# A larger grouping of TensorE's work within an attention head

## The chip, the cores and the metric

The kernel runs on one core of one Trainium2 chip. The metric is the device time of one execution in microseconds (us), as the median of several executions. TensorE (PE) does all matrix products and writes them to PSUM, eight banks of 512 fp32 values per partition. VectorE (DVE) and ScalarE (ACT) read PSUM; GpSimd (POOL) works on SBUF alone, and SyncE (SP) issues most DMAs. Each engine runs its own list of instructions in order and waits on semaphores for the others.

## The reference

Three layers follow one another; the change touches the first.

```
scores = scale * q @ k.T                 # 4 x 8 heads, 576 positions, 64 wide
scores = where(block_i >= block_j, scores, -1e9)   # causal by blocks of 64
attn = exp(scores - max(scores)); attn /= sum(attn) + 1e-9
out1 = attn @ v
out2 = top-2 mixture of 8 experts (512 -> 1024 -> 512, relu) on out1
out3 = (h * clip(h + 3, 0, 6) / 6) @ w_out, with h = out2 @ w_in
```

## The kernel before

The 32 heads of the attention run one after another on TensorE, but three heads are in work at any time. The 576 positions of a head are cut into five tiles of 128 (tile 4 has 64). For each head TensorE has these pieces, each a small helper in the PE block:

- `maxima(h, tiles)` (line 1036): rough scores of a tile's queries against all keys up to them, only to find each row's maximum. The five tiles are called M4, M3, M2, M0 and M1 here, by tile number. They share PSUM banks 0 and 1: M4 lies across the middle of both, M3 fills bank 0, M2 and M0 bank 1, and M1 the start of bank 0. So M3 and M2 wait until DVE has reduced M4 (`max_done` at 5h + 1), and M1 waits until DVE has reduced M3 (`max_done` at 5h + 2).
- DVE reduces each tile to minus its row maximum (line 777), always in the order 4, 3, 2, 0, 1. Between the reductions of tile 4 and tile 3 it finishes an earlier head (`head_out`, lines 794 to 802: division of the outputs by the row sums), and after every eighth head also a sum of gate logits over the eight heads (line 807).
- `max_row(h)` (line 1060), called R here: four matmuls that turn the five columns of maxima into one row. It waits until all five reductions of its head are done. ACT then copies the row into `q_aux` (lines 628 and 629, `row_placed`).
- `scores(h, parts)` (lines 1076 and 1077), S0 to S3: the exact scores, transposed, with the maximum subtracted as one more row of the product. S0 waits for `row_placed`. ACT takes the exponential of each part (line 638).
- `outputs(h, tiles)` (line 1093), O0 to O4: exponentials times values, for query tile t over t + 1 key tiles. Each fp32 matmul shows as two records in the trace.
- `v_gates(pair)` (line 1048), V: five fp32 matmuls for the gates, once for every two heads. It too waits until M3 of its head has been reduced, and a DVE copy (line 784) follows.

The order is written out by hand in the loop `for h in range(-2, BH)`. Iteration h holds the outputs of head h, the max row and scores of head h + 1 and the maxima of head h + 2. The order before is M4, R, O0, O1, M3, O2, S0, M2, M0, S1, O3, [V], M1, S2, S3, O4.

Head h + 2 can start only when DMAs have copied its high parts (`copied`, issued by SP, lines 350 and 351). At the start of the program SP issues the copies for head 2 only after POOL has finished some constants (`const_ready`) and after eight small loads of noise (lines 399 and 402); the loads of `q` and `k` for heads 4 and 5 (lines 325 and 327) come behind them. ACT's list holds the work of head 4 (line 617, which needs that load) ahead of the copies of head 1's max row (line 628).

Of the kernel before, what the change touches and what calls it, by code (L numbers as in the profile page):

```python
# [15 lines left out]
def build_attention_moe(nc, q_t, k_t, v, v_t, w_gate, w_noise, noise, w1, w2, w_in, w_out, out):  # L16
# [60 lines left out]
    with ExitStack() as ctx:  # L77
# [193 lines left out]
        def max_view(t):  # L271


            at = {4: 512 - S // 2, 3: 0, 2: 512, 0: 512 + 3 * P, 1: 0}[t]
            return flat[:, at:at + min(P * (t + 1), S)]
# [9 lines left out]
        def ex_at(c, q):  # L285

            return K0_LATE + q - CUT if c == 0 and q >= CUT else K_OFF[c] + q - c * P

        def st_view(h, n, lo, hi):

            at = EXP_PARTS[n][0]
            return bank[:, ST_BANK + (4 * h + n) % 3, lo - at:hi - at]
# [21 lines left out]
        def _(sp):  # L314
# [124 lines left out]

            wait_reg(zeros_ready, 1)  # L440
            _, filled = tile_bounds(sp, E - 1)

            def zero_tile(e):
# [35 lines left out]
        def _(pool):  # L479
# [91 lines left out]
            def gather_tile(t, base):  # L571
# [9 lines left out]
                wait_reg(h_lo, USES * t + SUB)  # L581

            _, total = tile_bounds(pool, E - 1)
            with pool.Fori(0, total) as t:
                gather_tile(t, t * TM)
# [20 lines left out]
        def _(act):  # L606
# [93 lines left out]
            with act.Fori(0, E // 2) as e2:  # L700
                for par in range(2):
                    lo, hi = tile_bounds(act, 2 * e2 + par)
                    with act.Fori(lo, hi) as t:
                        expert_tile(t, par)

            _, total = tile_bounds(act, E - 1)
            for u in range(HEAD_UNITS):
                weights_hi(1, u, total)
# [301 lines left out]
        def _(pe):  # L1010
# [9 lines left out]
            def maxima(h, tiles):  # L1020


                r = h % RING
                for t in tiles:
                    if t == 4:
                        pe.wait_ge(copied[r], 32 * (h // RING) + 32)
                        if h >= 1:
                            pe.wait_ge(max_done, 5 * h)
                            pe.wait_ge(vg_done, (h + 1) // 2)
                    elif t in (2, 3):  # L1030
                        pe.wait_ge(max_done, 5 * h + 1)
                    elif t == 1:
                        pe.wait_ge(max_done, 5 * h + 2)
                    view, w = max_view(t), min(P * (t + 1), S)
                    for c0, c1 in [(0, w)] if t < FULL else [(0, w // 2), (w // 2, w)]:
                        last = t_.matmul(view[:, c0:c1], q_aux[0:MROW, r, t * P:(t + 1) * P],  # L1036
                                         k_aux[0:MROW, r, c0:c1], start=True, stop=True)
                    if t != 2:
                        last.then_inc(max_ready, 1)

            def v_gates(pair):

                pe.wait_ge(vt_loaded[pair % 2], 16 * (pair // 2) + 16)
                pe.wait_ge(max_done, 10 * pair + 2)
                if pair == 0:
                    pe.wait_ge(gate_loaded, 64)
                for t in range(NT):
                    last = t_.matmul(flat[:, VG_AT + t * 2 * G2:VG_AT + t * 2 * G2 + WN],  # L1048
                                     v_tr[pair % 2][:, t * P:(t + 1) * P], gates[:, pair % DC, :],
                                     start=True, stop=True)  # L1050
                last.then_inc(vg_ready, 1)

            def max_row(h):


                pe.wait_ge(max_done, 5 * h + 5)
                if h >= 1:
                    pe.wait_ge(row_placed, h)
                for t in range(FULL):
                    last = t_.matmul(bank[0:MROW + 2, ROW_BANK, t * P:(t + 1) * P], negmax[h % 2][:, t, :],  # L1060
                                     ident_r[:], start=True, stop=True)
                last.then_inc(row_out, 1)

            def scores(h, parts):

                r = h % RING
                for n in parts:
                    if n == 0:
                        pe.wait_ge(lo_done, 2 * h + 2)
                        pe.wait_ge(row_placed, h + 1)  # L1070
                    if 4 * h + n >= 3:
                        pe.wait_ge(exp_done, 4 * h + n - 2)
                    for c, q0, q1 in ST_PIECES[n]:
                        at = ex_at(c, q0)
                        view, keys = st_view(h, n, at, at + q1 - q0), slice(c * P, (c + 1) * P)
                        t_.matmul(view, k_hl[:, r, keys], q_lh[:, r, q0:q1], start=True, stop=False)  # L1076
                        last = t_.matmul(view, k_aux[0:MROW + 1, r, keys], q_aux[0:MROW + 1, r, q0:q1],  # L1077
                                         start=False, stop=True)
                    last.then_inc(st_ready, 1)

            def outputs(h, tiles):

                pair, i = h // 2, h % 2
                for t in tiles:
                    if t == 0:
                        pe.wait_ge(v_loaded[pair % 2], 48 * (pair // 2) + 48)
                        pe.wait_ge(vg_done, pair + 1)
                        if h >= 2:
                            pe.wait_ge(o_done, h - 1)
                    pe.wait_ge(exp_done, 4 * h + (1, 2, 3, 4, 4)[t])  # L1090
                    for c in range(t + 1):
                        at, v_at = ex_at(c, t * P), (i * NT + c) * ON
                        last = t_.matmul(bank[:, O_BANK + i, t * ON:t * ON + WN], ex[h % 2][:, at:at + P],  # L1093
                                         v_all[pair % 2][:, v_at:v_at + WN], start=c == 0, stop=c == t)
                if t == FULL:
                    last.then_inc(pv_ready, 1)
# [3 lines left out]
            pe.wait_ge(rows_placed, 32)  # L1100
            for h in range(-2, BH):
                more, now, out_ = h + 2 < BH, 0 <= h + 1 < BH, h >= 0
                if more:
                    maxima(h + 2, (4,))
                if now:
                    max_row(h + 1)
                if out_:
                    outputs(h, (0, 1))
                if more:
                    maxima(h + 2, (3,))  # L1110
                if out_:
                    outputs(h, (2,))
                if now:
                    scores(h + 1, (0,))
                if more:
                    maxima(h + 2, (2, 0))
                if now:
                    scores(h + 1, (1,))
                if out_:
                    outputs(h, (3,))  # L1120
                if more:
                    if h % 2 == 0:
                        v_gates((h + 2) // 2)
                    maxima(h + 2, (1,))
                if now:
                    scores(h + 1, (2, 3))
                if out_:
                    outputs(h, (4,))


            pe.wait_ge(r_pe, 1)
# [156 lines left out]
```

## Time and profile before

| what | value |
|---|---|
| median of 3 executions | 1246.09 us (1244.62 to 1247.55) |
| the profiled execution: its time / its span | 1245.77 us / 1244.1 us |
| TensorE busy, share of the span | 1135.7 us, 91% |
| VectorE busy | 481.9 us, 39% |
| ScalarE busy | 407.2 us, 33% |
| mean granted TensorE clock | 0.967 of full speed |

Busy time says how long an engine had at least one instruction running. TensorE's matmuls overlap: a record lasts longer than the matmul holds the array, so the cost of a piece is read from the end of the piece before it to its own end. Attention takes about the first 270 us of the span, the routing lies around 270 to 330 us, and the experts and the last layer take the rest.

### The profile page before, as it was taken

To read this page: it belongs to the slowest core of one execution; us is meant where nothing else is said; L and a number is where in the kernel's file an instruction comes from. 1 tells how busy PE (TensorE), PEld (TensorE's weight loads), DVE (VectorE), ACT (ScalarE), POOL (GpSimd) and SP (SyncE) were. 2 spreads that over 40 slices of the span, in tenths; PEclk is the share of its full clock that TensorE was granted. 3 is DMA by queue.
4 is the path that set the end of the run, shared out by engine and by line. 5 is a ranking of instruction groups with operands and counts; after the bars stand their busy time and mean duration, and the time that the engine had idled before them with its cause. 6 is when DMAs were issued, how large, how long until landed. Compare 5 with 4: busy or idle time off the path is not lost.

```text
span 1244.1 us, 17886 instructions
## 1 busy us (share of the span) xinstructions
PE 1135.7 (91%) x6649; PEld 1040.7 (84%) x6650; DVE 481.9 (39%) x894; ACT 407.2 (33%) x755; POOL 219.0 (18%) x200
## 2 busy tenths in 40 slices
PE   2799999962699999999999999849999999999998
PEld 2699999952598989888898989649999999999997
DVE  3255555545234343434333333344333333333322
ACT  2355555530223232323333332323222222222322
POOL 5264646303301010101010101041001010100000
PEclk9999999986699999999999999959999999999999
DMA  8578876500634343434342524251011111010000
GB/s 209 117 177 193 211 175 154 134 20 4 221 118 152 116 150 124 152 110 152 126 157 104 194 96 139 94 169 35 17 43 35 43 34 42 20 39 0 26 1 26
DMA packets 82146, 128.38 MB, mean 103 GB/s; under 512 B 31712, under 2 KB 41008, under 8 KB 82096
## 3 DMA queue, kind: packets, MB, share of 16 engines
q1 hardware_dynamic: 73024, 95.96, 27.2%
q0 software_dynamic: 6768, 21.26, 5.7%
q10 hardware_dynamic: 2304, 10.49, 2.0%
q8 instruction: 32, 0.52, 0.2%
q14 instruction: 18, 0.15, 0.0%
HBM read 86.94 MB, written 30.49 MB: 94 GB/s over the span
## 4 chain that ended last, share of the span: by engine, by line
PE 89%; DVE 3%; DMA 3%; issue 1%; ACT 1%; POOL 1%; SPq 1%; POOLq 0%; ACTq 0%; DVEq 0%
PE bank L1018 23%; PE bank L1017 23%; PE bank L1016 23%; PE bank L1093 9%; PE bank L1036 3%; PE bank L1077 2%; PE bank L1076 2%; PE bank L1048 2%; PE bank L1156 1%; PE bank L1060 1%; PE bank L1213 1%; DMA xg<-x_rows,idx 1%; DMA gb<-y_slots,route_tok 1%; DMA k_raw<-in_k_t 1%; DVE xtl L912 1%
## 5 line engine op out<-in xcount | busy, mean ns | idle before, releaser
L987 DVE SCALAR_TENSOR_TENSOR gg<-tt,bank 128x384 f32<-128x384 f32 x96 | 53.1, 554 | 208.0 <-ACT tt L727 208.0
L777 DVE TENSOR_REDUCE negmax<-bank 128x1 fp32r<-128x576 f32 (+4 forms) x160 | 83.5, 541 | 129.7 <-PE bank L1036 129.7
L1093 PE MATMUL bank<-v_aug,ex 128*128 128x128 f32 x960 | 131.5, 280 | 0.0
L1093 PEld LDWEIGHTS bank<-v_aug,ex 128*128 128x128 f32 x960 | 124.0, 195 | 2.4
L727 ACT ACTIVATE tt<-bank 128x384 f32<-128x384 f32 x96 | 47.2, 492 | 235.7 <-PE bank L1018 235.7
L638 ACT ACTIVATE ex<-bank 128x448 f32<-128x448 f32 (+2 forms) x128 | 60.9, 502 | 81.5 <-PE bank L1077 81.5
L1036 PE MATMUL bank<-k_aux,q_aux 96*128 96x288 f32 (+2 forms) x192 | 61.0, 374 | 28.3 <-DMA q_lh<-q_aux 26.2
L931 DVE SCALAR_TENSOR_TENSOR ht0l<-bank,ht0h 128x320 fp32r<-128x320 f32 x64 | 30.8, 490 | 139.8 <-ACT ht0h L680 139.8
L1016 PE MATMUL bank<-xth,wa 128*128 128x320 f32 x256 | 80.2, 313 | 1.5 <-DVE xtl L912 1.5
L1017 PE MATMUL bank<-xtl,wa 128*128 128x320 f32 x256 | 80.0, 312 | 0.0
L1018 PE MATMUL bank<-xth,wa 128*128 128x320 f32 x256 | 79.8, 312 | 0.0
L1016 PE MATMUL bank<-xth,wb 128*128 128x320 f32 x256 | 79.1, 309 | 0.0
L1017 PE MATMUL bank<-xtl,wb 128*128 128x320 f32 x256 | 79.0, 309 | 0.0
L1018 PE MATMUL bank<-xth,wb 128*128 128x320 f32 x256 | 79.0, 309 | 0.0
L680 ACT ACTIVATE ht0h<-bank 128x320 fp32r<-128x320 f32 x64 | 27.3, 438 | 152.7 <-PE bank L1018 152.7
L931 DVE SCALAR_TENSOR_TENSOR ht1l<-bank,ht1h 128x320 fp32r<-128x320 f32 x64 | 31.4, 490 | 108.4 <-ACT ht1h L680 108.4
L680 ACT ACTIVATE ht1h<-bank 128x320 fp32r<-128x320 f32 x64 | 28.1, 438 | 135.0 <-PE bank L1018 135.0
L573 POOL DMA_DIRECT2D idx<-slot_token x9 | 5.3, 594 | 369.4 <-DVE xtl L912 352.4
L596 POOL DMA_INDIRECT ga<-y_slots,route_tok x18 | 18.1, 1005 | 295.4 <-DVE x L963 237.8
L1016 PE MATMUL bank<-x2t0h,wa 128*128 128x384 f32 x192 | 66.7, 347 | 1.5 <-DVE x2t0l L969 1.5
L1018 PE MATMUL bank<-x2t0h,wa 128*128 128x384 f32 x192 | 65.7, 342 | 0.0
L1017 PE MATMUL bank<-x2t0l,wa 128*128 128x384 f32 x192 | 65.6, 342 | 0.0
(188 smaller groups left out, 2904.1 us busy)
## 6 DMA issues: line engine op xcount, KB each, us to landing
stage<-in_moe_w SPq DMA_DIRECT2D x64, 512.0 KB, 3.4
y_slots<-zeros SPq DMA_DIRECT2D x40, 256.0 KB, 2.4
k_raw<-in_k_t SPq DMA_DIRECT2D x32, 288.0 KB, 5.2
y_slots<-ybuf ACTq DMA_DIRECT2D x8, 768.0 KB, 3.3
q_raw<-in_q_t SPq DMA_DIRECT2D x16, 288.0 KB, 4.0
v_tr<-in_v_t SPq DMA_DIRECT2D x16, 288.0 KB, 5.2
k_aux<-k_hl SPq DMA_DIRECT2D x32, 144.0 KB, 2.6
q_lh<-q_aux SPq DMA_DIRECT2D x32, 144.0 KB, 2.9
```

Source lines behind the costliest of these rows:

```text
L638: a.activation(ex[h % 2][:, lo:hi], st_view(h, n, lo, hi), ACT.Exp, scale=SCALE).then_inc(exp_done, 1)
L680: a.activation(ht[f % 2][0][:, i * HALF:(i + 1) * HALF], bank[:, 5 + (SUB + n) % 3, 0:HALF], ACT.Relu).then_inc(h_hi, 1)
L727: a.activation(tt[:], bank[:, 3 + f % 4, 0:T2], ACT.Relu, bias=0.5, scale=1.0 / 6.0).then_inc(relu_ready, 1)
L777: d.reduce_max(negmax[h % 2][:, at[0], at[1]:at[1] + 1], max_view(t), AX.X, negate=True).then_inc(max_done, 1)
L931: d.scalar_tensor_tensor(out=at[1], in0=bank[:, 5 + (SUB + n) % 3, 0:HALF], scalar=0.0, in1=at[0].bitcast(F32), op0=ALU.max, op1=ALU.subtr ...
L987: d.scalar_tensor_tensor(out=gg[f % 2][:], in0=tt[:], scalar=1.0, in1=bank[:, 3 + f % 4, 0:T2], op0=ALU.min, op1=ALU.mult).then_inc(g_read ...
L1016: t_.matmul(dst, ah, bh, start=start, stop=False)
L1017: t_.matmul(dst, ah, bl, start=False, stop=False)
L1018: return t_.matmul(dst, al, bh, start=False, stop=stop)
L1036: last = t_.matmul(view[:, c0:c1], q_aux[0:MROW, r, t * P:(t + 1) * P], k_aux[0:MROW, r, c0:c1], start=True, stop=True)
L1048: last = t_.matmul(flat[:, VG_AT + t * 2 * G2:VG_AT + t * 2 * G2 + WN], v_tr[pair % 2][:, t * P:(t + 1) * P], gates[:, pair % DC, :], star ...
L1093: last = t_.matmul(bank[:, O_BANK + i, t * ON:t * ON + WN], ex[h % 2][:, at:at + P], v_all[pair % 2][:, v_at:v_at + WN], start=c == 0, sto ...
```

## The change

Only the order of calls in that loop changes. Iteration h now runs O0, O1, R, O2, O3, S0, S1, M4, S2, S3, M3, M2, M0, O4, [V], M1. The calls, their operands, their waits and the lists of the other engines stay as they were.

```
             for h in range(-2, BH):
                 more, now, out_ = h + 2 < BH, 0 <= h + 1 < BH, h >= 0
+                if out_:
+                    outputs(h, (0, 1))
+                if now:
+                    max_row(h + 1)
+                if out_:
+                    outputs(h, (2, 3))
+                if now:
+                    scores(h + 1, (0, 1))
                 if more:
                     maxima(h + 2, (4,))
                 if now:
-                    max_row(h + 1)
+                    scores(h + 1, (2, 3))
+                if more:
+                    maxima(h + 2, (3, 2, 0))
                 if out_:
-                    outputs(h, (0, 1))
-                if more:
-                    maxima(h + 2, (3,))
...
                 if more:
                     if h % 2 == 0:
                         v_gates((h + 2) // 2)
                     maxima(h + 2, (1,))
-                if now:
-                    scores(h + 1, (2, 3))
-                if out_:
-                    outputs(h, (4,))
```

The first place is TensorE's list from M4 to M3. Before, in iteration 0 (L1036 288 wide is M4, 512 wide is M3; L1060 is R, L1093 the outputs, L1076 and L1077 the scores):

```order
L1036 MATMUL bank<-k_aux,q_aux 128x288 [waits vg_done,max_done,copied2]
L1036 MATMUL bank<-k_aux,q_aux 128x288
L1060 MATMUL bank<-ident_r,negmax 98x128 [waits row_placed,max_done]
L1060 MATMUL bank<-ident_r,negmax 98x128 x3
L1093 MATMUL bank<-v_aug,ex 128x128 [waits exp_done,vg_done,v_loaded0]
L1093 MATMUL bank<-v_aug,ex 128x128 [waits exp_done]
L1093 MATMUL bank<-v_aug,ex 128x128
L1036 MATMUL bank<-k_aux,q_aux 128x512 [waits max_done]
```

And now, in iteration 1 (L1036 384 and 128 wide are M2 and M0):

```order
L1036 MATMUL bank<-k_aux,q_aux 128x288 [waits vg_done,max_done,copied3]
L1036 MATMUL bank<-k_aux,q_aux 128x288
L1076 MATMUL bank<-q_lh,k_hl 128x192 [waits exp_done]
L1077 MATMUL bank<-q_aux,k_aux 128x192
L1076 MATMUL bank<-q_lh,k_hl 128x320
L1077 MATMUL bank<-q_aux,k_aux 128x320
L1076 MATMUL bank<-q_lh,k_hl 128x192 [waits exp_done]
L1077 MATMUL bank<-q_aux,k_aux 128x192
L1036 MATMUL bank<-k_aux,q_aux 128x512 [waits max_done]
L1036 MATMUL bank<-k_aux,q_aux 128x384 [waits max_done]
L1036 MATMUL bank<-k_aux,q_aux 128x128
```

Between M4 and the wait of M3 stood R, O0 and O1; now S2 and S3 stand there.

The second place is TensorE's list over V and M1 (L1036 256 wide) to the next R. Before, from V of iteration 0 to M4 of iteration 1, behind which R stands:

```order
L1048 MATMUL bank<-gates,v_tr 128x128 [waits max_done,vt_loaded1]
L1048 MATMUL bank<-gates,v_tr 128x128 x4
L1036 MATMUL bank<-k_aux,q_aux 128x256 [waits max_done]
L1076 MATMUL bank<-q_lh,k_hl 128x192 [waits exp_done]
L1077 MATMUL bank<-q_aux,k_aux 128x192
L1076 MATMUL bank<-q_lh,k_hl 128x320
L1077 MATMUL bank<-q_aux,k_aux 128x320
L1076 MATMUL bank<-q_lh,k_hl 128x192 [waits exp_done]
L1077 MATMUL bank<-q_aux,k_aux 128x192
L1093 MATMUL bank<-v_aug,ex 128x128 [waits exp_done]
L1093 MATMUL bank<-v_aug,ex 128x128 x4
L1036 MATMUL bank<-k_aux,q_aux 128x288 [waits vg_done,max_done,copied3]
```

And now, from O4 of iteration 0 on:

```order
L1093 MATMUL bank<-v_aug,ex 128x128 [waits exp_done]
L1093 MATMUL bank<-v_aug,ex 128x128 x4
L1048 MATMUL bank<-gates,v_tr 128x128 [waits max_done,vt_loaded1]
L1048 MATMUL bank<-gates,v_tr 128x128 x4
L1036 MATMUL bank<-k_aux,q_aux 128x256 [waits max_done]
L1093 MATMUL bank<-v_aug,ex 128x128 [waits exp_done,vg_done,v_loaded0]
L1093 MATMUL bank<-v_aug,ex 128x128 [waits exp_done]
L1093 MATMUL bank<-v_aug,ex 128x128
L1060 MATMUL bank<-ident_r,negmax 98x128 [waits row_placed,max_done]
```

Between M1 and R stood S2, S3, O4 and M4; now O0 and O1 alone. Between M3 and V or M1 stood O2, S0, M2, M0, S1 and O3; now M2, M0 and O4.

The third place is the start, TensorE's list of iteration -1 (head 1's maxima, head 0's row and scores). Before:

```order
L1036 MATMUL bank<-k_aux,q_aux 128x288 [waits vg_done,max_done,copied1]
L1036 MATMUL bank<-k_aux,q_aux 128x288
L1060 MATMUL bank<-ident_r,negmax 98x128 [waits max_done]
L1060 MATMUL bank<-ident_r,negmax 98x128 x3
L1036 MATMUL bank<-k_aux,q_aux 128x512 [waits max_done]
L1076 MATMUL bank<-q_lh,k_hl 128x384 [waits row_placed,lo_done]
```

And now:

```order
L1060 MATMUL bank<-ident_r,negmax 98x128 [waits max_done]
L1060 MATMUL bank<-ident_r,negmax 98x128 x3
L1076 MATMUL bank<-q_lh,k_hl 128x384 [waits row_placed,lo_done]
L1077 MATMUL bank<-q_aux,k_aux 128x384
L1076 MATMUL bank<-q_lh,k_hl 128x128
L1077 MATMUL bank<-q_aux,k_aux 128x128
L1076 MATMUL bank<-q_lh,k_hl 128x448
L1077 MATMUL bank<-q_aux,k_aux 128x448
L1036 MATMUL bank<-k_aux,q_aux 128x288 [waits vg_done,max_done,copied1]
```

R of head 0 no longer stands behind M4 of head 1.

## Rows read from the trace of the kernel before

**Rows 1.** The page: the chain that ended last, share of the span by engine.
```profile
PE 89%; DVE 3%; DMA 3%; issue 1%; ACT 1%; POOL 1%; SPq 1%; POOLq 0%; ACTq 0%; DVEq 0%
```

**Rows 2.** Two stretches: length, busy us of PE, PEld, DVE, ACT, POOL; granted clock, DMA.
```profile
55.00:262.00 207.00, 207.00 (x1688) 204.81 (x1687) 107.22 (x282) 114.17 (x233) 103.19 (x70) 1.00 0.69 160
...
380.00:390.00 10.00, 9.46 (x55) 7.90 (x54) 5.78 (x8) 4.66 (x9) 0.58 (x1) 1.00 0.26 91
```

**Rows 3.** PE in order of time, iteration 21: start, duration, line, operands, count.
```profile
194.37 0.51 PE L1036 MATMUL bank<-k_aux,q_aux 96*128 96x288 f32 x2
194.72 0.48 PE L1060 MATMUL bank<-ident_r,negmax 128*98 128x128 f32 x4
195.04 0.88 PE L1093 MATMUL bank<-v_aug,ex 128*128 128x128 f32 x6
195.73 0.50 PE L1036 MATMUL bank<-k_aux,q_aux 96*128 96x512 f32 x1
...
197.16 0.28 PE L1077 MATMUL bank<-q_aux,k_aux 97*128 97x128 f32 x1
197.27 0.45 PE L1036 MATMUL bank<-k_aux,q_aux 96*128 96x384 f32 x2
...
198.02 1.05 PE L1093 MATMUL bank<-v_aug,ex 128*128 128x128 f32 x8
198.83 0.36 PE L1036 MATMUL bank<-k_aux,q_aux 96*128 96x256 f32 x1
...
199.64 0.28 PE L1077 MATMUL bank<-q_aux,k_aux 97*128 97x192 f32 x1
199.76 1.30 PE L1093 MATMUL bank<-v_aug,ex 128*128 128x128 f32 x10
```

**Rows 4.** DVE and PE's weight loads in the same iteration, in order of time.
```profile
194.92 0.76 DVE L777 TENSOR_REDUCE negmax<-bank 128x1 fp32r<-128x576 f32 x1 [1.47 <-PE bank L1036]
196.56 0.68 DVE L777 TENSOR_REDUCE negmax<-bank 128x1 fp32r<-128x512 f32 x1
195.73 0.19 PEld L1036 LDWEIGHTS bank<-k_aux,q_aux 96*128 96x128 f32 x1
```

**Rows 5.** PE in order of time in the first expert tile: 512-wide matmuls, and a wait.
```profile
379.68 0.40 PE L1018 MATMUL bank<-wa,ht0l 128*128 128x512 f32 x1
379.91 0.40 PE L1016 MATMUL bank<-wa,ht0h 128*128 128x512 f32 x1
...
384.02 0.65 PE L1156 MATMUL bank<-ident,xg 128*128 128x128 f32 x4 [0.54 <-DVE xtl L912]
```

**Rows 6.** DVE by line and shape, 55 to 262 us: count, busy us, mean ns, idle before.
```profile
L777 DVE TENSOR_REDUCE negmax<-bank 128x1 fp32r<-128x576 f32 x29 | 22.0, 758 | 45.9 <-PE bank L1036 45.9
...
L807 DVE TENSOR_REDUCE logits<-head_lg 128x80 f32<-128x640 f32 x3 | 3.8, 1281 | 0.1
```

**Rows 7.** DVE at the start, in order of time: three reductions in a row, then M1's.
```profile
22.22 1.35 DVE L777 TENSOR_REDUCE negmax<-bank 128x1 fp32r<-128x512 f32 x3 [0.89 <-PE bank L1036]
25.74 0.42 DVE L777 TENSOR_REDUCE negmax<-bank 128x1 fp32r<-128x256 f32 x1 [2.16 <-PE bank L1036]
```

**Rows 8.** The start, in order of time: PE, ACT, POOL and SP's queue.
```profile
26.54 0.82 PE L1036 MATMUL bank<-k_aux,q_aux 96*128 96x288 f32 x2 [0.84 <-DVE v_aug L784]
27.16 0.81 PE L1060 MATMUL bank<-ident_r,negmax 128*98 128x128 f32 x4
39.80 0.85 PE L1036 MATMUL bank<-k_aux,q_aux 96*128 96x288 f32 x2 [6.60 <-DMA q_lh<-q_aux]
46.52 0.66 PE L1076 MATMUL bank<-q_lh,k_hl 128*128 128x384 f32 x1 [2.17 <-issue]
44.90 0.68 ACT L617 ACTIVATE q_aux<-q_raw 64x576 fp32r<-64x576 f32 x1 [11.22 <-DMA k_raw<-in_k_t]
31.76 0.23 POOL L540 MEMSET nz<- 128x160 f32 x1
37.85 0.64 SPq L325 DMA_DIRECT2D q_raw<-in_q_t  x1
```

More of the change, by code:

```diff
@@ L1105, in _ @@
                 if now:
-                    max_row(h + 1)
+                    scores(h + 1, (2, 3))
+                if more:
+                    maxima(h + 2, (3, 2, 0))
                 if out_:
-                    outputs(h, (0, 1))
-                if more:
-                    maxima(h + 2, (3,))
-                if out_:
-                    outputs(h, (2,))
-                if now:
[L1114 to L1120, printed above, removed]
+                    outputs(h, (4,))
                 if more:
@@ L1124, in _ @@
                     maxima(h + 2, (1,))
-                if now:
-                    scores(h + 1, (2, 3))
-                if out_:
-                    outputs(h, (4,))
             pe.wait_ge(r_pe, 1)
```

## The prediction, made before the changed kernel ran

> **What bounds the kernel now.** I read four views. The chain that ended last is TensorE for 89% of the span [rows 1], so what counts in the attention is whether TensorE has work. The stretches come next: from 55 to 262 us PE is busy for 207.00 of 207 us at a clock share of 1.00, while DVE is busy for 107 us and ACT for 114 us [rows 2]. TensorE is the bound there, and the order before leaves nothing to win except what overlapping records may hide. The timeline of one head [rows 3, 4] is for that: taking each piece from the end of the one before to its own end, it shows which wait comes close. Last is the start [rows 8], where PE does wait for long: M4 of head 2 starts at 39.80 after 6.60 us without work, and S0 of head 1 at 46.52 after another 2.17 us.
>
> Regrouping saves TensorE no work. In the steady stretch fp32 matmuls stand about 0.11 us apart, whatever stands beside them: ten records of outputs last 1.30 us and six last 0.88 us, so each further one adds (1.30 - 0.88) / 4 = 0.105 [rows 3]. A page of the Trainium skill would make a gain of larger groups (Perfetto Trace Analysis, Matmul Optimizations: matmuls should run back to back in batches, because the engine scales with its use). By the row the matmuls already run back to back at the full clock, and I count no gain. The same page also says that independent groups should rotate through PSUM banks, so that their evacuation overlaps the next group (Optimizing Tensor Performance). That speaks against this change, which puts M4, M3, M2 and M0, all in two banks, close together; the rows give it its price.
>
> **The steady heads, term a: M3 waits for the reduction of M4.** M4 ends at 194.37 + 0.51 = 194.88. DVE starts its 576-wide reduction at 194.92 and ends at 195.68; the weight load of M3 starts at 195.73, 0.05 later [rows 4], and M3 ends at 195.73 + 0.50 = 196.23 [rows 3]. From the end of M4 to that of M3 at least 1.35 us pass, whatever TensorE does between. Before, R (to 195.20, 0.32) and O0, O1 (to 195.92, 0.72) stood there. M3's own time is 0.23, the distance of 512-wide matmuls in the expert stage [rows 5]. That is 1.27, so 0.08 us of waiting is there already, too short to be seen as a gap. Now S2 and S3 stand there: from the end of M1 (198.83 + 0.36 = 199.19) to 199.92, 0.73 [rows 3]. With M3 that is 0.96, and 1.35 - 0.96 = 0.39 is waited. The loss is 0.39 - 0.08 = 0.31 us a head. The reduction lasts 0.758 on the mean of 29 [rows 6], so this recurs in every head. The two orders differ so in iterations 1 to 29 (iterations -1 and 0 run at the slow clock, where S2 and S3 last longer than the reduction): **29 x 0.31 = 9.0 us**. If refilling the array costs 0.06 less or more than in the row, it is 7.3 or 10.7.
>
> **Term b: R waits for the reduction of M1.** Count from the end of M4. M3 ends at 1.35; M2 and M0 add 197.72 - 197.44 = 0.28 (1.63), O4 201.06 - 199.92 = 1.14 (2.77), M1 199.19 - 199.07 = 0.12 (2.89) [rows 3]. DVE starts M3's reduction 1.64 after that of M4, with the output of an earlier head between [rows 4], so at 1.68; three reductions in a row take 1.35 [rows 7], to 3.03, and M1's, 0.42 long and overlapping the one before a little, ends near 3.37. R follows with 0.05 for the wait and some 0.6 from weight load to end (four matmuls after a wait take 0.65 [rows 5]; those of R are narrower): 4.02. Without a wait it would be 2.89 + 0.72 + 0.32 = 3.93, so 0.09 is lost. In an iteration with V, M1 ends ten records later, at about 4.01, its reduction at 4.47 and R at 5.12, against 5.05: 0.07. These differences are small against what I know of their parts; I take 0.10, with ends of 0 and 0.20: **29 x 0.10 = 2.9 us**, between 0 and 5.8. ACT's copy of the row is covered: O2 and O3, 14 records of 0.11 or 1.5 us, stand between R and S0. At the start, from the end of ACT's work ahead of the copy (44.90 + 0.68 = 45.58) to S0 at 46.52, the copy and its wait took 0.94 [rows 8].
>
> **Term c: V waits behind the sum of eight heads.** After heads 7, 15 and 23 DVE makes a 1.28 us sum [rows 6] between the reductions of M4 and M3, in iterations 8, 16 and 24, all with V. M3's reduction then ends at 0.04 + 1.64 + 1.28 + 0.68 = 3.64 after M4. V waits for it (its list of waits has max_done). V's first matmul would end at 2.77 + 0.11 = 2.88; now its weights load at 3.69 and it ends some 0.32 later (0.65 less three distances of 0.11 [rows 5]), at 4.01. The loss is 1.13 three times, **3.4 us**. Before, O2, S0, M2, M0, S1 and O3 stood between M3 and V and covered it. In other heads M3's reduction ends at 2.36 and O4 at 2.77; a weight load starts 0.2 to 0.3 before the end of the matmul ahead of it (M3's began 0.19 before the end of O1 [rows 3, 4]), so V and M1 come free just in time, with about 0.1 to spare.
>
> **The start, term d.** R of head 0 started at 27.16 behind M4 of head 1, which started at 26.54 after a DVE copy [rows 8]. The last reduction that R needs ends at 25.74 + 0.42 = 26.16 [rows 7]. R can now load at 26.21 and, at the slow clock of this stretch (0.81 for the four matmuls against 0.48 later [rows 3, 8]), end at about 27.2 instead of 27.97: 0.75 earlier. Everything in a chain behind it moves by as much: ACT's row and then its part of `k`, POOL's constants (31.76), SP's noise loads, the load of `q` and `k` (37.85), ACT's work on it (44.90), and so S0 of head 1 (46.52 [rows 8]). TensorE does O0 to O3 of head 0 while it waits, so behind that S0 eight records of O3 (0.89) are gone from iteration 0, and M4 and M3 (0.23 for 512 columns, so 0.36 for both) are added: 0.5 less at the full clock, up to twice that at the slow one. I take 0.75 + 0.5 = 1.25: **-1.2 us**. The clock may also rise earlier or later than before in this stretch, by an amount that the trace cannot tell, so the ends are -2.6 and -0.3.
>
> The queues: DVE, ACT, POOL and SP keep their lists. SP's copies and loads hang on ACT's work of three heads ahead and on V, and both keep their place in an iteration to within a microsecond. The last two iterations have no maxima and lose nothing.
>
> **The sum.** 9.0 + 2.9 + 3.4 - 1.2 = 14.1 us. The profiled execution took 1245.77 us, so 1259.9; it lies 0.3 below the median of the runs, and from that median the forecast is **1260.2 us**.
>
> **The rivals.**
> 1. *No wait for M3, faster.* If the reduction of M4 came back within S2 and S3, TensorE would never wait, the 0.08 that stands before would go (29 x 0.08 = 2.3) and the start would give up to 2.6: 1246.1 - 4.9 = 1241.2. It decides at 0.73 us from the end of M4 to the release of M3. Against it: 0.04 + 0.76 + 0.05 = 0.85 in rows 4. 3%.
> 2. *The waits overlap further.* If what M3 waits is given back (b zero, M2 and M0 quicker behind a wide M3, by 0.05 a head) and c is half, the sum is 7.3 - 1.5 + 1.7 - 2.6 = 4.9: 1251. 8%. Only with still smaller parts does it come within 0.2% of before; 3%.
> 3. *DVE's chain becomes the bound of every head.* M1 and V have about 0.1 us to spare behind M3's reduction. If DVE's finishing of outputs ran 0.3 longer beside TensorE's denser writes, 0.2 more would be lost each head, 29 x 0.2 = 5.8: 1266. It decides where M3's reduction ends later than some 2.45 us after M4; for it speaks that the margin is so small, against it that DVE's rows differ little from head to head (the mean of 29 is the 0.76 of the one). 8%.
> 4. *The clock falls.* If the short waits let the granted clock drop to 1.2 GHz for half the stretch, 100 us of work would take about 0.81 / 0.48 = 1.7 times as long: over 1320 us. Against it: the expert stage waits 0.54 us in a row for DVE [rows 5] and PE is busy for 9.46 of 10 us, with the clock at 1.00 [rows 2]. 2%. The Trainium skill knows such a case (TensorE: Matmul & The Clock Gate, A second HAM failure mode: short idle times between matmul groups that cycle through PSUM make the clock swing between its levels); by that rule this rival would be the forecast, and rows 2 and 5 do not bear it out.
>
> **How the numbers follow.** The forecast has 79%. Its terms span 7.3 to 10.7, 0 to 5.8, 3 to 4 and -2.6 to -0.3, or 7.7 to 20.2 together, and all at one end is unlikely: 1254 to 1266 holds nearly all of it and part of rivals 2 and 3, some 8 in 10 of the whole. A measurement of this kernel tells 0.2%, 2.5 us, from no change. Faster than that is rival 1, 3%; within it the end of rival 2, 3%; slower 94%.
>
> **What would show it.** On the changed profile M3's weight load starts about 0.85 us after M4 ends while S3 ended 0.1 before, with PE waiting for DVE (line 777) in some 29 heads; three longer waits of V near the sums of line 807; every steady head about 0.4 us longer than before; S0 of head 1 at about 45.8 us. Heads of the old length would refute a and b, and no gap at V would refute c. A first steady head that starts later than before would refute d. A clock share under 1.00 between 60 and 260 us would mean rival 4.

## The result and the profile after

The changed kernel takes **1260.04 us** (median of 4, 1259.4 to 1261.84); the kernel before took 1245.57 us beside it (median of 4, 1244.62 to 1247.55). The ratio is 1.012, with a 95% interval from 1.0105 to 1.0134: 14.5 us slower. The forecast was 1260.2. The profiled execution took 1261.84 us, its span is 1260.2.

First, where the time lies. These are TensorE's rows, in order of time, at both ends of the attention of the kernel before:

```profile
19.64 0.58 PE L1036 MATMUL bank<-k_aux,q_aux 96*128 96x288 f32 x1 [19.64 <-DMA q_lh<-q_aux]
...
263.80 2.06 PE L1093 MATMUL bank<-v_aug,ex 128*128 128x128 f32 x17
```

And these are TensorE's rows of the kernel after, in order of time: both ends, the start, a head whose V waits (near 172) and an ordinary head (207 to 211).

```profile
19.89 0.82 PE L1036 MATMUL bank<-k_aux,q_aux 96*128 96x288 f32 x2 [19.89 <-DMA q_lh<-q_aux]
...
26.46 0.93 PE L1060 MATMUL bank<-ident_r,negmax 128*98 128x128 f32 x4 [0.52 <-DVE negmax L777]
...
45.50 0.66 PE L1076 MATMUL bank<-q_lh,k_hl 128*128 128x384 f32 x1 [7.23 <-issue]
...
168.26 0.42 PE L1036 MATMUL bank<-k_aux,q_aux 96*128 96x288 f32 x2
...
170.11 1.33 PE L1093 MATMUL bank<-v_aug,ex 128*128 128x128 f32 x10
172.46 1.35 PE L1048 MATMUL bank<-gates,v_tr 128*128 128x128 f32 x10 [1.03 <-DVE negmax L777]
...
207.06 0.43 PE L1036 MATMUL bank<-k_aux,q_aux 96*128 96x288 f32 x2
...
207.94 0.27 PE L1077 MATMUL bank<-q_aux,k_aux 97*128 97x192 f32 x1
208.34 0.73 PE L1036 MATMUL bank<-k_aux,q_aux 96*128 96x512 f32 x3
208.91 1.33 PE L1093 MATMUL bank<-v_aug,ex 128*128 128x128 f32 x10
209.99 0.36 PE L1036 MATMUL bank<-k_aux,q_aux 96*128 96x256 f32 x1
210.19 0.83 PE L1093 MATMUL bank<-v_aug,ex 128*128 128x128 f32 x6
210.90 0.56 PE L1060 MATMUL bank<-ident_r,negmax 128*98 128x128 f32 x4
...
276.76 2.96 PE L1093 MATMUL bank<-v_aug,ex 128*128 128x128 f32 x25
```

From the first matmul to the end of the last output the attention lasted 263.80 + 2.06 - 19.64 = 246.22 us before and 276.76 + 2.96 - 19.89 = 259.83 after. So 13.6 us of the difference are in the attention. The profiled executions lie 16.1 apart; of the rest, 1.9 are in the routing (40.16 and 42.09 us from its first matmul to the first transposes of the gathered rows), which the change leaves alone and which took between 38.68 and 42.09 in the fourteen profiles of this study.

Three views answer to rows shown ahead of the prediction. The first line is the chain that ended last by engine [rows 1]: TensorE 87% instead of 89%, DVE 6% instead of 3%. The second is the stretch from 55 to 262 us [rows 2]: PE is busy for 200.44 of 207 us instead of 207.00, at a clock share of 1.00 as before. The third is the view of waits from 60 to 280 us (us in total, times, longest).

```profile
PE 87%; DVE 6%; DMA 3%; issue 2%; ACT 1%; POOL 1%; SPq 0%; POOLq 0%; ACTq 0%; DVEq 0%
```

```profile
55.00:262.00 207.00, 200.44 (x1564) 191.73 (x1562) 97.56 (x265) 105.91 (x219) 101.81 (x69) 1.00 0.67 157
```

```profile
PEld bank L1036 <- DVE negmax L777: 8.2, 28, 0.3
...
PEld bank L1048 <- issue: 3.6, 3, 1.2
PE bank L1048 <- DVE negmax L777: 3.1, 3, 1.0
```

These two waits are what the prediction called terms a and c: 28 weight loads of maxima (line 1036) wait for a reduction, 0.29 us each (the 29th, of iteration 1, lies ahead of the window), and three V (line 1048) wait some 1.2 us each. R's wait is too short for this view. DVE's and the weight loads' rows show all three; they answer to [rows 4] and [rows 7].

```profile
168.72 0.76 DVE L777 TENSOR_REDUCE negmax<-bank 128x1 fp32r<-128x576 f32 x1 [3.53 <-PE bank L1036]
...
170.48 1.24 DVE L807 TENSOR_REDUCE logits<-head_lg 128x80 f32<-128x640 f32 x1
171.64 1.34 DVE L777 TENSOR_REDUCE negmax<-bank 128x1 fp32r<-128x512 f32 x3
...
207.53 0.76 DVE L777 TENSOR_REDUCE negmax<-bank 128x1 fp32r<-128x576 f32 x1 [3.30 <-PE bank L1036]
...
209.17 1.68 DVE L777 TENSOR_REDUCE negmax<-bank 128x1 fp32r<-128x512 f32 x4
```

```profile
172.43 1.19 PEld L1048 LDWEIGHTS bank<-gates,v_tr 128*128 128x128 f32 x10 [1.19 <-issue]
...
208.34 0.53 PEld L1036 LDWEIGHTS bank<-k_aux,q_aux 96*128 96x128 f32 x3 [0.29 <-DVE negmax L777]
...
210.90 0.42 PEld L1060 LDWEIGHTS bank<-ident_r,negmax 128*98 128x98 f32 x4
```

In the ordinary head M4 ends at 207.06 + 0.43 = 207.49, DVE starts its reduction at 207.53 and ends at 208.29, and M3's weights load at 208.34; S3 had ended at 207.94 + 0.27 = 208.21. The last of four overlapping reductions ends at 209.17 + 1.68 = 210.85, and R's weights load at 210.90. In the other head the sum of line 807 stands ahead of M3's reduction; this ends at 171.64 + 0.68 = 172.32, and V's weights load at 172.43, though O4 had ended at 170.11 + 1.33 = 171.44.

Taking each piece from the end of the one before it to its own end, medians from 60 to 255 us, M3 costs 0.623 (0.310 before), R 0.418 (0.322), V 2.391 behind the three sums (1.117 elsewhere), and all else together some 0.015 a head less than before.

### The profile page after: what moved, and what is told of

The parts are those of the page before. It is cut to its first block, busy times and chain, and to the rows that moved or that the text cites. A ratio compares the mean times of both kernels' runs of the same rounds, so it can differ in the third digit from the quotient of the medians.

```text
span 1260.2 us, 17886 instructions
## 1 busy us (share of the span) xinstructions
PE 1144.8 (91%) x6649; PEld 1043.4 (83%) x6650; DVE 478.0 (38%) x894; ACT 404.9 (32%) x755; POOL 218.7 (17%) x200
## 4 chain that ended last, share of the span: by engine, by line
PE 87%; DVE 6%; DMA 3%; issue 2%; ACT 1%; POOL 1%; SPq 0%; POOLq 0%; ACTq 0%; DVEq 0%
PE bank L1018 23%; PE bank L1017 23%; PE bank L1016 23%; PE bank L1093 9%; PE bank L1036 3%; DVE negmax L777 2%; PE bank L1048 2%; PE bank L1076 2%; PE bank L1077 1%; PE bank L1150 1%; PE bank L1060 1%; PE bank L1207 1%; DMA xg<-x_rows,idx 1%; DMA gb<-y_slots,route_tok 1%; DMA k_raw<-in_k_t 1%
## 5 line engine op out<-in xcount | busy, mean ns | idle before, releaser
L777 DVE TENSOR_REDUCE negmax<-bank 128x1 fp32r<-128x576 f32 (+4 forms) x160 | 79.4, 537 | 149.3 <-PE bank L1036 149.3
L1093 PE MATMUL bank<-v_aug,ex 128*128 128x128 f32 x960 | 126.3, 281 | 0.0
L1093 PEld LDWEIGHTS bank<-v_aug,ex 128*128 128x128 f32 x960 | 116.4, 194 | 0.0
L1036 PE MATMUL bank<-k_aux,q_aux 96*128 96x288 f32 (+2 forms) x192 | 51.5, 351 | 24.8 <-DMA q_lh<-q_aux 19.9
L1076 PE MATMUL bank<-q_lh,k_hl 128*128 128x384 f32 (+2 forms) x192 | 59.6, 328 | 8.2 <-issue 7.2
```

The source lines that it names most:

```text
L777: d.reduce_max(negmax[h % 2][:, at[0], at[1]:at[1] + 1], max_view(t), AX.X, negate=True).then_inc(max_done, 1)
```

## The experiments

A measure without the start is used below: from the end of O4 of head 2 to that of head 28, by the timelines. These 26 heads hold 13 V and the three sums, all at the full clock. Two kernels that have the old order there, E3 and E9, took 182.02 and 182.04, the kernel before 182.00, so it repeats to some 0.05 us.

| kernel | 26 heads, us | median, us | before beside it | ratio (95%) |
|---|---|---|---|---|
| before | 182.00 | | | |
| after | 196.11 | 1260.04 | 1245.57 | 1.012 (1.0105 to 1.0134) |
| E1 M4 earlier | 185.81 | 1247.91 | 1244.39 | 1.0032 (1.0021 to 1.0043) |
| E2 M4 later | 209.55 | 1276.5 | 1244.39 | 1.0252 (1.0233 to 1.0271) |
| E4 sum late | 192.27 | 1255.76 | 1244.39 | 1.0094 (1.0077 to 1.0111) |
| E5 half the reduction | 188.77 | 1250.27 | 1244.39 | 1.0055 (1.0036 to 1.0075) |
| E3 new start only | 182.02 | 1246.47 | 1246.08 | 1.0005 (0.9996 to 1.0013) |
| E9 new iteration -1 only | 182.04 | 1248.58 | 1245.31 | 1.0022 (1.0012 to 1.0031) |
| E6 M4 ahead of S0 | 185.77 | 1248.37 | 1246.08 | 1.0019 (1.001 to 1.0028) |
| E7 and R behind O2 | 185.84 | 1248.08 | 1246.08 | 1.0016 (1.0007 to 1.0025) |
| E8 no short distance | 181.30 | 1243.43 | 1246.08 | 0.9983 (0.9975 to 0.9992) |
| E10 E6, `v` loads earlier | 184.17 | 1247.32 | 1245.31 | 1.0012 (1.0003 to 1.0021) |
| E11 E7, `v` loads earlier | 182.64 | 1245.72 | 1245.31 | 1.0002 (0.9993 to 1.0011) |
| E12 E8, `v` loads earlier | 179.92 | 1240.33 | 1245.31 | 0.9964 (0.9952 to 0.9977) |

All edits start from the changed kernel.

### E1 and E2: M4 one score earlier, and one later

```
E1:  scores(h + 1, (0,));       maxima(h + 2, (4,)); scores(h + 1, (1, 2, 3))
E2:  scores(h + 1, (0, 1, 2));  maxima(h + 2, (4,)); scores(h + 1, (3,))
```

> The changed order with one piece moved: M4 stands between S0 and S1 instead of behind S1. My theory (M3 waits for the reduction of M4, 0.39 us a head): S1 (0.46), S2 and S3 (0.73) and M3 itself (0.23) now fill 1.42 us of the 1.35 us that pass from M4's end to M3's, so the wait goes: 29 x 0.39 = 11.3 us less than the changed kernel, about 1248.7 us; R still waits some 0.1 us a head and V 1.2 us in three heads. Rival (the larger groups as such cost TensorE time, or M3 pays for standing directly ahead of M2 and M0 in the same two banks): the groups are nearly the same, so the time stays above 1257 us.

> The changed order with M4 moved the other way, behind S2. My theory: between M4 and M3 only S3 (0.21 us) is left, so M3 waits 1.35 - 0.21 - 0.23 = 0.91 us instead of 0.39: 29 x 0.52 = 15 us more than the changed kernel, about 1275 us. Rival (the loss comes from the grouping, which does not change here): within 2 us of 1260.

Measured: 1247.91 and 1276.5 us. The view of waits of E1, 60 to 262 us, has V's wait and none of line 1036:

```profile
PEld bank L1048 <- issue: 3.5, 3, 1.2
```

That of E2 has M3's wait in every head, longer:

```profile
PEld bank L1036 <- DVE negmax L777: 21.3, 26, 0.8
PE bank L1036 <- DVE negmax L777: 16.8, 26, 0.7
```

From the end of M4 to that of M3 the changed kernel takes 0.726 (S2, S3) + 0.623 = 1.35 us, and E2 0.202 (S3) + 1.148 = 1.35: the same with two scores between as with one. In E1 the three scores alone take 1.134, and M3 costs 0.255, without a wait. So the distance between M4 and M3 is what counts, in both directions: 26 heads get 10.3 us shorter with one score more between them and 13.4 longer with one less. Term a is shown, and with it that M3 waited a little before: its weights loaded 0.05 us behind the reduction there too [rows 4]. That wait is smaller than the 0.08 of the prediction: M3 cost 0.310 there and costs 0.255 here, so 0.055 if the place behind O1 costs no more than the one behind S3 (not shown).

### E5: half the columns for M4's reduction

```
-  d.reduce_max(negmax..., max_view(t), AX.X, negate=True)
+  d.reduce_max(negmax..., max_view(t)[:, 0:S // 2] if t == FULL else max_view(t), AX.X, negate=True)
```

> The changed kernel, with DVE reducing only the first 288 of the 576 columns of M4; the row maximum of tile 4 is left incomplete, which only changes the number that is subtracted before the exponential. My theory (the length of this reduction is what M3 waits for): the reduction takes about 0.30 us less, M3's wait falls from 0.39 to about 0.09 us, 29 x 0.30 = 8.7 us less than the changed kernel, about 1251.3 us. Rival (M3 pays a fixed price for following S3, or for the banks that it shares, whatever DVE does): within 1.5 us of 1260.

Measured: 1250.27 us. E1 could also have gained by what its order does to something else; here TensorE's order is that of the changed kernel. DVE's row for M4:

```profile
187.14 0.46 DVE L777 TENSOR_REDUCE negmax<-bank 128x1 fp32r<-128x288 f32 x1 [3.30 <-PE bank L1037]
```

The reduction is 0.76 - 0.46 = 0.30 us shorter, and M3 costs 0.321 instead of 0.623, also 0.30 less; R (0.41) and V (2.390) stay. M3's wait follows the length of this reduction. By M3 the 26 heads should be 26 x 0.302 = 7.85 shorter; they are 7.34 shorter, since two O0 with O1 took 0.47 and 0.29 longer than the others, waiting for `v` (below).

### E4: the sum over eight heads behind the last reduction

```
-  # in head_out, between the reductions of M4 and M3
+  def head_sum(h): ...        # line 807, as it was
+  # after the reduction of M1 and the copy of v_gates:
+      if before is not None:
+          head_sum(before)
```

> The changed kernel with DVE's sum over eight heads (1.28 us) moved from between the reductions of M4 and M3 to behind the last reduction of the iteration. My theory (V waits for M3's reduction behind the sum, 1.28 us in each of three heads): the three waits go, 3.8 us less than the changed kernel, about 1256.2 us, and the profile shows no gap at V. Rival (the sum only shifts the wait to R or to the next M4, since DVE has as much to do): within 1 us of 1260, with longer waits at R or M4 in iterations 8, 16 and 24.

Measured: 1255.76 us. The same head as above, DVE in order of time:

```profile
168.95 1.34 DVE L777 TENSOR_REDUCE negmax<-bank 128x1 fp32r<-128x512 f32 x3
171.30 0.42 DVE L777 TENSOR_REDUCE negmax<-bank 128x1 fp32r<-128x256 f32 x1 [1.01 <-PE bank L1042]
...
171.87 1.25 DVE L810 TENSOR_REDUCE logits<-head_lg 128x80 f32<-128x640 f32 x1
```

The view of waits keeps M3's (now line 1042) and has none of V:

```profile
PEld bank L1042 <- DVE negmax L777: 7.9, 27, 0.3
```

V costs 1.117 everywhere, and the 26 heads are 196.11 - 192.27 = 3.84 shorter, three times 1.28. Term c is shown by itself; M3 (0.624) and R (0.419) did not change, so the terms add.

### E3 and E9: the start by itself, two misses

E3 keeps the new order in iterations -1 and 0 and has the old one from iteration 1 on; E9 keeps it in iteration -1 alone, with an iteration 0 that leads over to the old order:

```
E9, iteration 0:  O0 O1 R O2 O3 S0 M4 S1 M3 M2 M0 V M1 S2 S3 O4
```

> The order before in iterations 1 to 29 and the changed order in iterations -1 and 0 alone. My theory (the changed order gains at the start, because R of head 0 no longer stands behind M4 of head 1 and outputs of head 0 run while DMAs are awaited): S0 of head 1 starts about 1 us earlier and the steady heads 1.5 us earlier, 1.5 us less than the kernel before, about 1243 us beside a kernel before of 1244.4, with no waits in the later heads. Rival (the later heads wait for copies that come no earlier, so the start gives nothing): the same as before, with new waits of M4 for copies in heads 3 to 6.

> The order before in iterations 1 to 29, the changed order in iteration -1, and in iteration 0 an order that begins as the changed one and ends as the one before (O0, O1, R, O2, O3, S0, M4, S1, M3, M2, M0, V, M1, S2, S3, O4), so that S2, S3 and O4 stand between M1 and the next M4 and no wait for DVE arises where the two orders meet. My theory (the start of the changed order gains 1.2 to 1.6 us): O4 of head 0 ends 1 to 1.6 us earlier than before, counted from TensorE's first matmul, and this stays, so attention is shorter by as much and the time 1 to 1.5 us less than before. Rival (what the start gains, the later heads give back): O4 of head 1 ends when it did before, and the time is the same.

Measured: 1246.47 us (no change) and 1248.58 (3.3 slower). Both expectations missed. Two rows of TensorE in E3 show the seam:

```profile
53.48 0.36 PE L1036 MATMUL bank<-k_aux,q_aux 96*128 96x256 f32 x1
54.68 0.50 PE L1036 MATMUL bank<-k_aux,q_aux 96*128 96x288 f32 x2 [0.84 <-DVE v_aug L784]
```

S0 of head 1 starts at 45.29, 1.2 earlier than before [rows 8], but the old iteration 1 opens with M4, which must wait for DVE's copy behind V and M1: my seam brought its own wait, and O4 of head 1 ends at 61.35, against 61.06 before. E9 avoids that seam but has two other waits, and there the clock rose late. TensorE's rows of E9:

```profile
45.37 0.66 PE L1076 MATMUL bank<-q_lh,k_hl 128*128 128x384 f32 x1 [6.75 <-issue]
...
48.11 1.22 PE L1036 MATMUL bank<-k_aux,q_aux 96*128 96x512 f32 x3
49.78 2.48 PE L1048 MATMUL bank<-gates,v_tr 128*128 128x128 f32 x10 [0.45 <-DVE negmax L777]
...
53.60 2.07 PE L1093 MATMUL bank<-v_aug,ex 128*128 128x128 f32 x10
```

Two stretches of E9, with columns as in [rows 2] (the clock is the third from the end):

```profile
54.00:55.00 1.00, 1.00 (x7) 1.00 (x6) 0.00 (x0) 0.84 (x3) 0.02 (x1) 0.50 0.40 141
55.00:56.00 1.00, 1.00 (x10) 1.00 (x10) 0.03 (x1) 0.00 (x0) 1.00 (x1) 0.91 0.01 5
```

Two of the changed kernel:

```profile
50.00:51.00 1.00, 1.00 (x7) 1.00 (x7) 1.00 (x2) 0.51 (x1) 0.35 (x1) 0.59 1.08 217
51.00:52.00 1.00, 1.00 (x12) 1.00 (x11) 0.34 (x2) 0.00 (x0) 1.00 (x1) 1.00 1.04 201
```

S0 starts 1.15 earlier again, but O4 of head 0 ends at 53.60 + 2.07 = 55.67, against 54.61 before: 1.06 lost. From S0's start to there E9 takes 10.30 us and the kernel before 8.09, and the pieces tell why. That O3 is gone from this stretch and M4 and M3 are in it, with S1 and M2 a little shorter, saves 0.85, as much as in the changed kernel. M3 waits (it costs 0.90, against 0.48 in the changed kernel at the same clock: 0.42), and V waits 0.45. V, M1, S2, S3 and O4 together cost 2.19 more without that wait, because TensorE was at the lower level, 1.2 GHz, until 55.2, where the changed kernel went to 2.4 GHz at 50.8. Ten records of O4 last 2.07 us, against 1.30 in [rows 3]. So the earlier chain and the exchange of pieces are real, 1.15 + 0.85 = 2.0 us in E9, but what is left of them at the end of the iteration depends on waits and on when the clock rises. By the clock's records in all profiles that was between 49.74 and 55.19 us, and 52.05 before. The rows don't say what sets the moment: in E9 TensorE had worked without a gap since 49.78, in the changed kernel since 45.50. The rest of E9's 3.3 us lies behind the attention, in stages that its edit leaves alone: in the profiles 1.1 in the routing (41.30 against 40.16) and 0.9 after it.

### E6, E7, E8: orders without the short distances

```
E6:  O0 O1 R O2 O3 M4 S0 S1 S2 S3 M3 M2 M0 O4 [V] M1
E7:  O0 O1 O2 R O3 M4 S0 S1 S2 S3 M3 M2 M0 O4 [V] M1
E8:  O0 O1 R O2 M4 O3 O4 S0 M3 M2 M0 S1 S2 [V] M1 S3
```

> The changed order with M4 ahead of S0. My theory: M3's wait is gone as with M4 between S0 and S1 (11.3 us less than the changed kernel), V's three waits fall from 1.28 to about 0.7 us since 0.46 us more stand between M4 and V, and R still waits 0.1 us a head: about 1 to 1.5 us less than the kernel with M4 between S0 and S1, which took 3.5 us more than before; so 2 to 2.5 us more than before. Rival (what is left of the loss is not R and V): as with M4 between S0 and S1, or slower.

> The kernel with M4 ahead of S0, and R moved behind O2. My theory (R waits 0.1 us a head for DVE's reduction of M1): with 0.67 us of O2 between, R no longer waits, 2.8 us less than with R behind O1; but only O3 and M4 (1.16 us) then stand between R and S0, and ACT's copy of the row with its wait takes 0.93 us to the weight load, which may cost S0 up to 0.1 us a head: 0 to 2.8 us less. Rival (R's 0.1 us is the price of following fp32 matmuls, not a wait): the same distance from the end of the outputs to R's end, 0.41 us, and no gain.

> Order O0, O1, R, O2, M4, O3, O4, S0, M3, M2, M0, S1, S2, V, M1, S3, chosen from the measured pieces so that no wait is left: 1.35 us and more between M4 and M3, over 2.5 us between M3 and V, S3 between M1 and R, 2.7 us between R and S0. My theory: every head loses also the 0.08 us at M3 that the order before has, and the start gains its 1.5 us: 3 to 5 us less than before, about 1240 beside a kernel before of 1244.4. Rival (TensorE has a price for changing between fp32 and fp32r work that the order before already keeps low): no faster than before.

Measured: 1248.37, 1248.08 and 1243.43 us. The pieces came out as their distances say. M3 costs 0.254 in E6 and E7. R costs 0.319 in E7, where twelve records of outputs stand between it and M1, and in E8, where S3, O0 and O1 do; in E6 it still costs 0.41. With M4 four scores earlier than M3, V's weights wait 0.6 behind a sum instead of 1.2, and in E8 that wait is gone. E6, 2.3 above the kernel before, and E7, 0.3 below E6, lie in their expected ranges, E8 with 2.65 below the kernel before just outside. But a wait came up that I had named nowhere. The view of waits of E7, 60 to 262 us:

```profile
PEld bank L1093 <- DMA v_aug<-in_v: 3.6, 3, 1.4
PE bank L1093 <- DMA v_aug<-in_v: 3.0, 3, 1.2
```

E6 has one such wait, of 1.5 us. By pieces, the outputs that open an iteration lost 1.7 us in E6 (2.41 instead of 0.67, once) and 4.0 in E7 (2.84, 2.51, 2.49 and 1.48 instead of 1.34). The 2.3 between them take back what R's place gave E7: 26 x (0.411 - 0.319) = 2.4. So E6 and E7 met their ranges with a loss in them that the expectations did not have. SP's queue tells a part of why; in E7, in order of time:

```profile
67.28 0.33 SPq L332 DMA_DIRECT2D v_tr<-in_v_t  x1
67.65 0.98 SPq L339 DMA_DIRECT2D v_aug<-in_v  x2
```

The load of `v` for O0 (line 339) stands behind the load of the transposed `v` of a later pair (line 332), and that waits for V. In the new orders V ends the iteration and O0 opens the next one. Before, SP issued this load at 67.04, in the changed kernel at 68.13; there no head waits for it: its last part landed at 73.04, and O0 of head 4 started at 74.50, in heads that are 0.4 us longer. The place in the queue is not all. In E6 the last part was issued at 68.56 and landed at 72.62, in E7 at 68.68 and 74.58. Why the same load took 4.1 us in one and 5.9 in the other, no run tests.

### E10, E11, E12: the same three with the `v` loads ahead

```
-                        load_vt(pair + 1)
                     if h >= 6:
                         load_v(pair - 1)
+                    if pair + 1 < PAIRS:
+                        load_vt(pair + 1)
```

> The kernel with M4 ahead of S0, and on SP the loads of v ahead of the load of v_t, so that they no longer stand behind a wait for V. My theory (with M3's wait gone, O0 of some heads waits for loads of v that SP issues only after V, which now ends the iteration): the wait of 1.5 us for v in the profile of the kernel with M4 ahead of S0 goes, attention is 1 to 1.5 us shorter. Rival (the loads of v are late because the DMA engines are full): the wait stays or moves to another load.

> The kernel with R behind O2, and the same earlier loads of v. My theory: its three waits for v (3.0 us in the profile) go; then only V's three waits of some 0.7 us are left, attention is 246.1 us long from TensorE's first matmul, as before, and 2.5 us shorter than with R behind O1 and the same loads. Rival (moving R gives nothing): the same as with R behind O1.

> The order without waits, and the same earlier loads of v. My theory: its waits for v (0.4 us in the profile) go, attention is 242.9 us long, the time 2.6 to 3.5 us less than before. Rival (earlier loads of v collide with the copies that M4 waits for): M4 waits for copies and the time is as before.

Measured: 1247.32, 1245.72 and 1240.33 us. The view of waits of E10 has only V's three left, the rest of term c:

```profile
PEld bank L1049 <- issue: 1.8, 3, 0.6
PE bank L1049 <- DVE negmax L778: 1.3, 3, 0.5
```

The wait for `v` is gone, and the 26 heads are 1.6 us shorter than E6's (1 to 1.5 was expected for the attention). The view of E11 has two short waits for `v` beside V's:

```profile
PEld bank L1094 <- DMA v_aug<-in_v: 0.7, 2, 0.5
PE bank L1094 <- DMA v_aug<-in_v: 0.3, 1, 0.3
```

E10 and E11 differ by R's place alone: 184.17 - 182.64 = 1.5 us in 26 heads. By pieces R gives 2.4, and three times O0 to O2 still took longer in E11 (1.87, 1.66 and 1.44 instead of 1.34, 0.95 in all): 2.4 - 0.95 = 1.45. In the whole attention of the two profiles the difference is only 0.3, a miss against my expectation; there the clock rose 2.8 us later in E11 (53.69 against 50.85), which at half the clock costs some 1.4 (an estimate). The medians are 1.6 apart. So term b is shown at its size.

E12 waits nowhere in the steady heads. TensorE's rows of one:

```profile
155.60 0.51 PE L1037 MATMUL bank<-k_aux,q_aux 96*128 96x288 f32 x2
155.96 2.17 PE L1094 MATMUL bank<-v_aug,ex 128*128 128x128 f32 x18
...
158.50 0.68 PE L1037 MATMUL bank<-k_aux,q_aux 96*128 96x512 f32 x3
```

Between M4 and M3 now stand eighteen records of outputs and S0, 2.5 us, far above 1.35. Its 26 heads take 179.92, 2.08 less than before, or 0.08 a head. By pieces: M3 costs 0.284 instead of 0.310, and M2 with M0 0.235 instead of 0.284, since they follow M3 directly. It is the fastest version of the study, 0.9964 of the kernel before (0.9952 to 0.9977), and it has larger groups too, at other distances. But the steady heads give the smaller part of that. The expectation was 242.9 us of attention and a time 2.6 to 3.5 less than before; the profile has 239.75, 6.5 less than before, and the time is 5.0 less, so it was missed. Only 2.1 of the 6.5 lie in the 26 heads. Most of the rest is at the start, where O3 and O4 of head 0 now stand ahead of S0 of head 1 (45.60) and end at 43.61, while TensorE would wait, and where the clock rose at 49.74; how much each of the two gives, no run separates.

## Why the prediction was right

**The time.** 1260.2 was forecast, 1260.04 measured. An agreement to 0.2 us is luck. The terms give 14.1 us, all in the attention, which is 13.6 longer; the medians lie 14.5 apart, and in the profiles stages that the change leaves alone make up the rest. The forecast was also counted from 1246.09, where the kernel before took 1245.57 beside the changed one.

**Term a, M3 behind M4's reduction.** Predicted 0.31 a head, measured 0.623 - 0.310 = 0.313. Each step is in the rows: 0.04 to the reduction, 0.76 for it, 0.05 to the weight load. E1 takes the wait away, E2 lengthens it and E5 shortens it by just what it takes from the reduction. Right, and shown from three sides. The two waits whose difference this is were both put a little too long, since M3 alone costs 0.255 (E1, behind S3 as in the changed kernel) and not 0.23: 0.37 instead of 0.39, and about 0.055 instead of 0.08.

**Term b, R behind M1's reduction.** Predicted 0.10 a head from small differences, measured 0.418 - 0.322 = 0.096. The reductions' end was put 3.37 after the end of M4 and lies at 210.85 - 207.49 = 3.36. E7, E8 and E11 take the wait away by distance.

**Term c, V behind the sum of eight heads.** Predicted 3 x 1.13 = 3.4, measured 3 x 1.28 = 3.84 (E4). The step that was off is the price of the wait: the reduction ends 172.32 - 168.68 = 3.64 after M4, as predicted, but V's weights load 0.11 behind it and not 0.05, and what is left, some 0.09, lies between that load and V's end, where the prediction had taken the row of another wait [rows 5].

**Term d, the start.** Predicted -1.2 (between -2.6 and -0.3), 0.75 for the earlier S0 of head 1 and 0.5 for the exchange of O3 for M4 and M3 behind it. S0 starts at 45.50 instead of 46.52, 1.02 earlier, though I had put it at about 45.8, and M1 of iteration 0 ends at 53.05 instead of 54.61: -1.56, or -1.81 counted from the first matmul (19.89 and 19.64), as the attention is. The 0.5 had a slip: 0.36 for M4 and M3 counts one of M4's two matmuls, and with both it is 0.49, which leaves 0.4 at the full clock. By pieces the exchange saved 0.85, at the lower clock, and V, S2, S3 and O4 took 0.31 back, because more of them ran at that clock. Had the clock risen at 52.05 as before, and not at 50.8, some 0.6 of the gain would be gone (an estimate: half of the time between). So chain and exchange are shown, here and in E9; what is left of them stays open by a microsecond or two with the clock, and E3 and E9, which were to show the term alone, lost it to the clock and to waits of their own. The prediction had this in the term's ends, not in its sum.

**The sum.** Counted from the first matmul, 29 x 0.395 + 3.84 - 1.81 = 13.5, of the 13.6 that the attention shows. The 0.395 is what a head lost by the 26 heads, (196.11 - 182.00 - 3.84) / 26, and so 0.014 less than terms a and b: M2 and M0 behind M3 cost 0.05 less, as rival 2 had it, and the outputs 0.03 more.

**The queues.** This step failed without a cost here. SP's loads "hang on ACT's work of three heads ahead and on V, and both keep their place": V moved about 1 us later in the iteration and the user of the load moved to its beginning. In the changed kernel the waits of M3 cover that; in E6 and E7, without them, it cost 1.7 and 4.0 us. So this step was put at nothing, and what covered it was one of the waits that the sum counted.

**The rivals.** 1 (M3 never waits) is refuted by 28 waits of 0.29 us. E12, where M3 never waits, does gain 0.08 a head, but M3 gives only 0.026 of it, and M2 with M0 0.049. 2 was right in the 0.05 of M2 and M0, but b did not vanish and c was not half. 3: M3's reduction ends at 209.17 + 0.68 = 209.85, 2.36 after M4, as computed, and M1 follows O4 in 0.12; the small margin held in every head. 4: the clock share is 1.00 from 55 to 262 us with a short wait in every head (and in E2, with waits of up to 0.8 us), so the rule of the Trainium skill that was named there (TensorE: Matmul & The Clock Gate, A second HAM failure mode) is not seen in this stretch.

## What to carry to other kernels

Where TensorE already worked without gaps, regrouping its work saved little (0.08 us a head in E12); what it set was the distance between a producer and the consumer that waits for another engine's answer. Write down for each such pair the time from the end of the producer to the release of the consumer (here 0.04 + 0.76 + 0.05 us, and 1.35 to the consumer's end), and put at least that much independent work between them: one score more or less was worth over 10 us. After each wait that is taken away, look in the queues of the engines that were covered by it, DMA issues included, for what is late next.

## What the runs showed of the hardware

A wait costs more than the gap that is seen. Before M3's weight load TensorE shows no work for 208.34 - 208.21 = 0.13 us, but M3 cost 0.623 - 0.255 = 0.37 more than without a wait. The 0.3 of gaps for `v` in E11 cost 0.95. I read it so, from the rows of weight loads, that the load which otherwise runs beside the matmul ahead of it then stands alone; no run tests that by itself.

The time from DVE's end to the weight load that waits for it had two values. M3, with one semaphore in its list, and R, with two, loaded 0.05 us after it; V, with two, loaded 0.11 after it behind all three sums, and M4 in E3, with three, as much after DVE's copy. So the number of semaphores does not decide it. In the lists above, the one that came late (`max_done`, and `vg_done` for M4) stands last for M3 and R and ahead of others for V and M4; no run changes that alone.

The moment at which TensorE's clock rises at the start differed by up to 5.5 us between the kernels of this study (49.74 to 55.19). At half the clock that is up to 2.7 us (an estimate), as much as the smaller effects studied here. The stages behind the attention differed as well, which no edit touches: the routing by 3.4 us. A stretch that lies between, such as the 26 heads, is the better measure of a change to the order.
